# Numerator of a rational activation built from the denominator's square, in a convolution and FFN kernel

### What does this kernel compute?

```python
w = exp(weight_gen - max); w = w / (sum(w) + 1e-9)          # (4, 4096, 8 heads, 7 taps)
x[b, s, head] = sum_k w[b, s, head, k] * x_pad[b, s + k, head]   # (16384, 192)
h = x @ w_in                                                # (16384, 2048)
P = a[0] + a[1] * h + a[2] * h**2 + a[3] * h**3
Q = 1.0 + abs(b[0]) * abs(h) + abs(b[1]) * h**2
out = (P / (Q + 1e-6)) @ w_out                              # (16384, 192)
```

### Which lines change?

Writing s = b1 h^2 for the square that the denominator needs anyway, the numerator becomes, up to the factor a3/b1, (s + c1) h + c2 s + c0, with c0, c1 and c2 the coefficients a0, a1 and a2 scaled by b1/a3 or 1/a3. The factor a3/b1 is multiplied into w_out once, by GpSimd, before its first group. ScalarE no longer makes the linear step; it makes the square first and then the scaled absolute value, in all six groups, and all groups but the very last one add the two by the accumulating DMA. The last adds them on GpSimd. VectorE makes (s + c1) h from PSUM and then c2 s + that from SBUF. TensorE may overwrite the banks of h after the first of the two. Some small steps on [128, 1..3] tiles prepare the coefficients, with values too small held at 1e-18.

```diff
--- before.py
+++ after.py
@@ -41,8 +41,7 @@
 RING = 4
 GATE_RING = 3
 BETA_RING = 3
-POOL_GROUPS = ()
-DMA_GROUPS = (0, 2, 3, 5)
+LEAST = 1e-18
 BANK0, BANK1 = 2, 5
 XT0, XT1 = 4, 1
 FIRST_XT1 = 3
@@ -88,6 +87,8 @@
         coef = sb("coef", [P, 6])
         absb = sb("absb", [P, 2])
         root = sb("root", [P, 3])
+        poly = sb("poly", [P, 3])
+        lead = sb("lead", [P, 4])
         ident = sb("ident", [P, P])
         minus_ident = sb("minus_ident", [P, P])
         xwin = [sb(f"xwin{n}", [P, (TOK + HALO) * D]) for n in range(2)]
@@ -187,19 +188,18 @@
         xt_lo_ready = sem("xt_lo_ready")
         h_ready = sem("h_ready")
         abs_ready = sem("abs_ready")
-        lin_ready = sem("lin_ready")
-        beta_by_pool = sem("beta_by_pool")
-        square_ready = sem("square_ready")
-        q_by_dma = [sem(f"q_by_dma{n}") for n in range(len(DMA_GROUPS))]
+        q_by_dma = [sem(f"q_by_dma{n}") for n in range(GROUPS)]
+        b1_ready = sem("b1_ready")
+        lead_steps = sem("lead_steps")
+        poly_ready = sem("poly_ready")
+        wo_scaled = sem("wo_scaled")
         root_log = sem("root_log")
         root_guess = sem("root_guess")
         root_inverse = sem("root_inverse")
         root_twice = sem("root_twice")
         root_ready = sem("root_ready")
-        num2_ready = sem("num2_ready")
-        h_used = sem("h_used")
-        q_by_dve = sem("q_by_dve")
-        q_by_pool = sem("q_by_pool")
+        odd_ready = sem("odd_ready")
+        num_ready = sem("num_ready")
         ln_ready = sem("ln_ready")
         inv_q_ready = sem("inv_q_ready")
         last_q_by_pool = sem("last_q_by_pool")
@@ -220,27 +220,16 @@
 
             return 8 * s + (16 - 8 * parity)
 
-        def by_dma(t, q):
-
-            return q in DMA_GROUPS and not (isinstance(t, int) and t == TILES - 1 and q == GROUPS - 1)
+        def last_of_all(t, q):
+
+            return isinstance(t, int) and t == TILES - 1 and q == GROUPS - 1
 
         def wait_q(engine, t, q):
 
-            if isinstance(t, int) and t == TILES - 1 and q == GROUPS - 1:
+            if last_of_all(t, q):
                 engine.wait_ge(last_q_by_pool, 1)
-                return
-            if q in DMA_GROUPS:
-                engine.wait_ge(q_by_dma[DMA_GROUPS.index(q)], 16 * t + 16)
-                return
-            by_pool = q in POOL_GROUPS
-            per_tile = len(POOL_GROUPS) if by_pool else GROUPS - len(POOL_GROUPS) - len(DMA_GROUPS)
-            before = sum((n in POOL_GROUPS) == by_pool for n in range(q + 1) if n not in DMA_GROUPS)
-            engine.wait_ge(q_by_pool if by_pool else q_by_dve, per_tile * t + before)
-
-        def wait_beta(engine, t, q):
-
-            per_tile = GROUPS - len(DMA_GROUPS)
-            engine.wait_ge(beta_by_pool, per_tile * t + sum(n not in DMA_GROUPS for n in range(q + 1)))
+            else:
+                engine.wait_ge(q_by_dma[q], 16 * t + 16)
 
         EVACUATE_AT = LAG - 1
 
@@ -343,33 +332,20 @@
                 pool.wait_ge(x_loaded[s], after_dmas(s, s))
                 for n in range(CONV_STEPS):
                     conv_step(s, n, s, s * CONV_STEPS, DVE_HEADS if s == 0 else 0)
-            pool.wait_ge(coef_ready, 1)
-
-            def group(t, odd, q, first):
-
-                if by_dma(t, q):
-                    n = DMA_GROUPS.index(q)
-                    g = place(odd, q)
-                    pool.wait_ge(square_ready, len(DMA_GROUPS) * t + n + 1)
-                    pool.sem_inc(pool_passed, 1)
-                    pool.dma_start(slot(den, g), slot(beta, g), accum_op=ALU.add).then_inc(q_by_dma[n], 16)
-                    return
-                if not first or q >= BETA_RING:
-                    wait_q(pool, t if q >= BETA_RING else t - 1, (q - BETA_RING) % GROUPS)
+            pool.wait_ge(lead_steps, 6)
+            pool.wait_ge(wo_loaded, 16)
+            pool.tensor_scalar(wo[:, :, :], wo[:, :, :], lead[:, 0:1], lead[:, 2:3], ALU.mult,
+                               ALU.mult).then_inc(wo_scaled, 1)
+
+            def group(t, odd, q):
+
+                g = place(odd, q)
                 pool.wait_ge(abs_ready, GROUPS * t + q + 1)
                 pool.sem_inc(pool_passed, 1)
-                g = place(odd, q)
-                pool.tensor_scalar(slot(beta, g), slot(den, g), absb[:, 1:2], absb[:, 0:1],
-                                   ALU.mult, ALU.add).then_inc(beta_by_pool, 1)
-                if isinstance(t, int) and t == TILES - 1 and q == GROUPS - 1:
-                    pool.wait_ge(beta_by_pool, (GROUPS - len(DMA_GROUPS)) * TILES + 1)
-                    pool.tensor_tensor(slot(den, g), slot(den, g), slot(beta, g), ALU.mult).then_inc(last_q_by_pool, 1)
-
-            def product(t, odd, q):
-
-                wait_beta(pool, t, q)
-                g = place(odd, q)
-                pool.tensor_tensor(slot(den, g), slot(den, g), slot(beta, g), ALU.mult).then_inc(q_by_pool, 1)
+                if last_of_all(t, q):
+                    pool.tensor_tensor(slot(den, g), slot(den, g), slot(beta, g), ALU.add).then_inc(last_q_by_pool, 1)
+                else:
+                    pool.dma_start(slot(den, g), slot(beta, g), accum_op=ALU.add).then_inc(q_by_dma[q], 16)
 
 
             STEPS_OF = (range(0, 3), range(3, 5), range(5, 7), range(7, 9), range(9, 11), range(11, 13))
@@ -381,9 +357,7 @@
                 done = CONV_STEPS * (t + 2)
                 start = 1 if first else 0
                 for q in range(GROUPS):
-                    group(t, odd, q, first)
-                    if q in POOL_GROUPS:
-                        product(t, odd, q)
+                    group(t, odd, q)
                     if taps_ahead and q == 1:
                         pool.wait_ge(conv_steps, done)
                         pool.wait_ge(max_ready, t + 1)
@@ -436,7 +410,7 @@
                 tap_exp(taps[s], pre_exp)
             act.wait_ge(small_loaded, 2 * 16)
             act.activation(absb[:, :], coef[:, 4:6], ACT.Abs).then_inc(coef_ready, 1)
-            act.wait_ge(coef_ready, 1)
+            act.wait_ge(b1_ready, 1)
             act.activation(root[:, 0:1], absb[:, 1:2], ACT.Ln, bias=1e-30).then_inc(root_log, 1)
             act.wait_ge(root_log, 1)
             act.activation(root[:, 0:1], root[:, 0:1], ACT.Exp, scale=0.5).then_inc(root_guess, 1)
@@ -500,19 +474,14 @@
                     if not first or q >= RING:
                         act.wait_ge(gate_ready, i - RING + 1)
                     act.wait_ge(h_ready, i + 1)
-                    if by_dma(t, q):
-                        if first and q == DMA_GROUPS[0]:
-                            act.wait_ge(root_ready, 1)
-                        act.activation(slot(den, g), h_of(q), ACT.Abs, scale=absb[:, 0:1]).then_inc(abs_ready, 1)
-                        if not first or q >= BETA_RING:
-                            wait_q(act, t if q >= BETA_RING else t - 1, (q - BETA_RING) % GROUPS)
-                        act.activation(slot(beta, g), h_of(q), ACT.Square, scale=root[:, 2:3]).then_inc(square_ready, 1)
-                    else:
-                        act.activation(slot(den, g), h_of(q), ACT.Abs).then_inc(abs_ready, 1)
                     if first and q == 0:
+                        act.wait_ge(root_ready, 1)
                         act.wait_ge(wi_lo_ready, 2 * PIECES)
-                    act.activation(slot(num, g), h_of(q), ACT.Identity, scale=coef[:, 3:4],
-                                   bias=coef[:, 2:3]).then_inc(lin_ready, 1)
+                    if not first or q >= BETA_RING:
+                        wait_q(act, t if q >= BETA_RING else t - 1, (q - BETA_RING) % GROUPS)
+                        act.wait_ge(num_ready, i - BETA_RING + 1)
+                    act.activation(slot(beta, g), h_of(q), ACT.Square, scale=root[:, 2:3])
+                    act.activation(slot(den, g), h_of(q), ACT.Abs, scale=absb[:, 0:1]).then_inc(abs_ready, 1)
                     if first and q == FIRST_XT1 - 1:
                         hi_part1(t + 1, 1 - odd, ops[:, 0, :])
                     if q == EVACUATE_AT and not first:
@@ -605,7 +574,27 @@
             pre_softmax_start(1, 1)
             pre_softmax_end(0, 0)
             pre_softmax_end(1, 1)
+            dve.wait_ge(coef_ready, 1)
+            dve.tensor_scalar(absb[:, 1:2], absb[:, 1:2], LEAST, None, ALU.max).then_inc(b1_ready, 1)
             pre_conv()
+            dve.tensor_scalar(lead[:, 0:1], coef[:, 3:4], 0.0, 2.0, ALU.is_ge, ALU.mult).then_inc(lead_steps, 1)
+            dve.wait_ge(lead_steps, 1)
+            dve.scalar_tensor_tensor(lead[:, 1:2], lead[:, 0:1], -1.0, coef[:, 3:4], ALU.add,
+                                     ALU.mult).then_inc(lead_steps, 1)
+            dve.wait_ge(lead_steps, 2)
+            dve.tensor_scalar(lead[:, 1:2], lead[:, 1:2], LEAST, None, ALU.max).then_inc(lead_steps, 1)
+            dve.wait_ge(lead_steps, 3)
+            dve.scalar_tensor_tensor(lead[:, 0:1], lead[:, 0:1], -1.0, lead[:, 1:2], ALU.add,
```

(40 more changed lines are left out.)

### Where does the old version spend its time?

One profiled execution on the slowest core, in us unless ns is written; L12 is line 12 of the kernel. 1 busy time (PEld: TensorE's weight loads), 2 busy tenths in 40 slices (PEclk: granted clock), 3 DMA queues, 4 the chain that ended last, 5 costly groups with the idle time before them and its releaser, 6 DMA issues.

```text
span 1354.9 us, 19118 instructions
## 1 busy us (share of the span) xinstructions
PE 1313.9 (97%) x6944; PEld 1183.6 (87%) x6944; DVE 1179.1 (87%) x826; ACT 1266.8 (93%) x1042; POOL 1073.5 (79%) x675
## 2 busy tenths in 40 slices
PE   6399999999999999999999999999999999999998
PEld 3298999999999999999999999999999999999998
DVE  6478899889989888988998988988988988988876
ACT  4489999999999999999999999999999999999997
POOL 7777888888888888888888888888888888887422
PEclk9699999999999999999999999999999999999999
DMA  6344454464464464454465455455445446444332
GB/s 212 79 88 94 118 137 100 113 137 92 106 137 114 99 137 111 90 134 117 96 137 120 90 125 125 100 124 130 90 115 134 101 114 137 87 105 104 82 70 70
DMA packets 35710, 151.45 MB, mean 112 GB/s; under 512 B 3952, under 2 KB 10352, under 8 KB 35696
## 3 DMA queue, kind: packets, MB, share of 16 engines
q0 software_dynamic: 18288, 99.88, 37.4%
q1 hardware_dynamic: 17120, 51.39, 11.4%
q10 hardware_dynamic: 288, 0.00, 0.0%
HBM read 38.80 MB, written 12.58 MB: 38 GB/s over the span
## 4 chain that ended last, share of the span: by engine, by line
PE 89%; ACT 4%; POOL 3%; DMA 2%; issue 1%; DVE 1%; SPq 0%; POOLq 0%; ACTq 0%
PE ops L722 46%; PE hps L712 41%; DMA den<-beta 1%; POOL conv L337 1%; POOL prod L333 1%; PE hps L688 1%; ACT num L514 1%; PE hps L695 1%; ACT den L480 1%; ACT beta L509 1%; ACT den L506 1%; DMA xwin<-in_x_windows 1%; ACT den L483 1%; DVE num L645 0%; PE ops L789 0%
## 5 line engine op out<-in xcount | busy, mean ns | idle before, releaser
L722 PE MATMUL ops<-wo,gate 128*128 128x192 f32 x4072 | 695.6, 327 | 19.7 <-DVE xt_hl L601 17.1
L722 PEld LDWEIGHTS ops<-wo,gate 128*128 128x128 f32 x4072 | 674.1, 190 | 37.2 <-DVE xt_hl L601 17.6
L645 DVE TENSOR_TENSOR num<-num,hps 128x1536 f32<-128x1536 f32 (+1 forms) x192 | 301.4, 1570 | 136.6 <-ACT num L514 136.6
L337 POOL TENSOR_TENSOR conv<-conv,prod 128x768 f32<-128x768 f32 (+1 forms) x192 | 397.3, 2069 | 15.0
L629 DVE SCALAR_TENSOR_TENSOR gate<-num,coef,den 128x1536 f32<-128x1536 f32 x191 | 396.6, 2076 | 9.2 <-ACT den L483 8.2
L333 POOL TENSOR_TENSOR prod<-xwin,taps 128x768 f32<-128x768 f32 (+1 forms) x192 | 337.3, 1757 | 3.5
L648 DVE SCALAR_TENSOR_TENSOR num<-num,coef,hps 128x1536 f32<-128x1536 f32 (+1 forms) x192 | 314.3, 1637 | 6.8
L514 ACT ACTIVATE num<-hps,coef 128x1536 f32<-128x1536 f32 (+1 forms) x192 | 286.7, 1493 | 0.0
L480 ACT ACTIVATE den<-den 128x1536 f32<-128x1536 f32 x191 | 258.3, 1352 | 22.4 <-DMA den<-beta 22.4
L483 ACT ACTIVATE den<-den 128x1536 f32<-128x1536 f32 x191 | 257.4, 1348 | 5.1
L355 POOL DMA_DIRECT2D den<-beta x127 | 111.9, 881 | 186.2 <-ACT beta L509 170.8
(11 more groups left out here) (66 smaller groups left out, 751.2 us busy)
## 6 DMA issues: line engine op xcount, KB each, us to landing
den<-beta POOLq DMA_DIRECT2D x127, 768.0 KB, 5.8
xwin<-in_x_windows SPq DMA_DIRECT2D x32, 960.0 KB, 4.7
out<-out_sb SPq DMA_DIRECT2D x31, 384.0 KB, 5.8
taps_raw<-in_weight_gen SPq DMA_DIRECT2D x32, 112.0 KB, 5.5
num<-in_w_in SPq DMA_DIRECT2D x4, 512.0 KB, 9.8
wo<-in_w_out SPq DMA_DIRECT2D x1, 1536.0 KB, 14.4
out<-out_sb SPq DMA_DIRECT2D x2, 192.0 KB, 1.9
coef<-in_a ACTq DMA_DIRECT2D x1, 2.0 KB, 2.9
```

What stands on the lines that cost most here:

```text
L337: pool.tensor_tensor(conv[parity][:, cols], conv[parity][:, cols], prod[k % 2][:, cols], ALU.add).then_inc(conv_steps, 1)
L645: dve.tensor_tensor(slot(num, g), slot(num, g), h_of(q), ALU.mult).then_inc(num2_ready, 1)
L722: last = pe.matmul(ops[:, j // 2, (j % 2) * D:(j % 2 + 1) * D], gate[:, g % GATE_RING, n * COLS + j * P:n * COLS + (j + 1) * P], wo[:, c, ...
```

### How long did it take before?

| what | value |
|---|---|
| time, median of 3 runs | 1354.31 us (1353.77 to 1354.61) |
| the profiled execution | span 1354.9 us; it has no time of its own beside the three runs |
| PE busy (TensorE matmul) | 1313.9 us, 97% |
| ACT busy (ScalarE) | 1266.8 us, 93% |
| DVE busy (VectorE) | 1179.1 us, 87% |
| POOL busy (GpSimd) | 1073.5 us, 79% |
| chain that ended last | PE 89%, ACT 4%, POOL 3%, DMA 2% |
| longest wait of PE | 17.1 us, once, in tile 0, for xt_hl of VectorE (L601) |
| wait of PE for the gate | 1.3 us, once, near the end |
| den<-beta DMA | 127 issues of 768 KB, median 5.8 us from issue to landing |
| DMA engines, middle of the span | 50% busy, 114 GB/s |

### Did it help?

Run time went up by 0.95%.

The changed kernel takes 1367.26 us, the kernel before 1354.46 us beside it: ratio 1.0095, 95% interval 1.0081 to 1.0109. It is slower by 12.8 us; 1354.0 us, range 1351.2 to 1358.5 us, had been forecast.

The account below looks back on a forecast made before the run. TensorE was taken to bound the kernel between start and end, with nothing from the middle. Start -0.7 us and end -0.2 us made -0.9 us, plus 0.6 us for contention: 1354.0 us, range 1351.2 to 1358.5 us.

Parts of the forecast that it names:

- That TensorE bounds the middle and that its work does not change: Middle windows: TensorE busy 400.00 of 400.00 and 450.00 of 450.00 us, its matmuls left alone, so nothing gained there.
- That ScalarE gets 6 us less per tile: Tiles: ScalarE loses the linear step, gains a square on two short groups, about 6 us less per tile of 40.3 us.
- That VectorE stays near 36 us per tile: Tiles: VectorE drops the multiplication and short denominator products, gains an SBUF-only pass priced at 2415 ns; stays near 36 us.
- That GpSimd gets lighter: Tiles: GpSimd loses its short-group pass; the prediction gave no size.
- That no TensorE wait arises in the tiles, at 0.6 us for contention: Tiles: no TensorE wait expected; 0.6 us added for contention between the extra SBUF pass and GpSimd.
- The start, -0.7 us from three terms: Start: scaling w_out first +3.7 us, first denominator's transfer -2.9 us, group 2's linear step off the chain -1.5 us.
- The end, -0.2 us: End: TensorE waits 1.3 us for the next-to-last gate; the new order keeps most of that, -0.2 us.

### Why was the prediction wrong?

The main cause of the 12.8 us: the new second pass of the numerator reads two tiles from SBUF and none from PSUM, and while such a pass runs, VectorE and GpSimd's convolution hold each other up. With the two passes regrouped so that each reads h from PSUM, and as many passes and transfers as before, the kernel took 1352.9 us, ratio 0.9975 (0.9966 to 0.9985) to the kernel before, where the change as made took 1367.5 us on the same chip, ratio 1.0079 (1.0062 to 1.0095).

**That TensorE bounds the middle and that its work does not change: right, but not enough.** Its busy time in 850 us of the middle fell only from 850.0 to 845.8 us. But a bound holds only while the others keep up, and here one of them stopped doing so.

**That ScalarE gets 6 us less per tile: right.** It fell from 389.2 to 331.7 us in 400, 5.8 us per tile.

**That VectorE stays near 36 us per tile: the step that failed.** The prediction priced the new pass like the gate, the pass on SBUF alone that the kernel had, at 2415 ns. That mean was taken in a kernel with 8 such passes in a tile, two of them short products; the change has 12. The new pass took 2896 ns on a long group, against 1.82 us where GpSimd was idle, the gate of a short group rose from 1404 to 2014 ns, and the long gate stayed at 2407 ns. Over a tile that is 1.9 us for the four long new passes, 0.2 us for the two short ones and 1.2 us for the two short gates: VectorE went from 36.5 to 39.8 us of a tile of 40.37 us. With half of GpSimd's convolution left out, and VectorE's code untouched, the same pass took 2104 ns and the kernel 1354.5 us, ratio 0.9983 (0.9973 to 0.9993). The Trainium skill, page "SBUF — State Buffer", section "Who interferes with whom", says that a VectorE instruction with two SBUF inputs contends with a GpSimd instruction that reads SBUF, and that one with at most one SBUF input, outside what it calls the 2-port perf modes, does not. The trace agrees for the long passes: with h from PSUM as one input this form of instruction takes 1806 to 1815 ns in every kernel here, whatever GpSimd does.

**That GpSimd gets lighter: wrong in sign.** Only its dropped short pass was counted, about 2.6 us twice in a tile. Its convolution steps went from 2103 and 1783 ns to 2588 and 2275 ns, so that it went from 338 to 372 us in 400. Both engines pay for a collision.

**That no TensorE wait arises in the tiles, at 0.6 us for contention: wrong by about 11 us.** Without slack on VectorE, two things cost time: the three tile intervals after the start (2.5 us) and four later stalls (8.5 us). Over a tile before TensorE's waits at 532.6, 859.0 and 1265.9 us VectorE had no gap of over 0.5 us. About 1.8 us of the longest were not waiting but matmuls at the lower clock: the granted clock fell to 0.53 after TensorE had stood 2.69 us. Three of the four stalls come one to two tiles after a delay of 0.7 to 1.3 us that all these kernels have, where GpSimd issues its 61st and its 114th DMA; with both passes on PSUM, and before the change, no TensorE interval grew after it. That the delay sets them off is argued from this order and not shown. With the pass on SBUF alone in half of the columns VectorE was 97% busy, the middle had no stall, and the time was 1.0003 (0.9993 to 1.0013) of the kernel before. So the loss in the middle begins between 97 and 98.5% of VectorE's time and does not grow in step with the pass times.

**The start, -0.7 us from three terms: the terms right in kind, the sum within the scatter of a start.** Scaling w_out took 3.9 us on GpSimd (3.7 forecast). The first transfer of den then took 6.0 us instead of 9.9 (7.0 forecast): it started to move at 51.2 us, after the load of the x window had ended at 50.1 us. From the arrival of den to the last conversion of tile 1's x, ScalarE needed 1.5 us less, as forecast. The first transposes past it came 1.9 us earlier in one profile of the changed kernel and 0.7 us later in another, so no net gain is shown. Leaving the scaling out changed next to nothing: 1366.8 us, ratio 1.0084 (1.0065 to 1.0103); the transfer then again took 10.0 us.

**The end, -0.2 us: measured +0.5 us,** of the same kind: the last long pass on SBUF alone met GpSimd's final addition and took 3.37 us.

**The more obvious suspect, the 64 added transfers, is cleared.** Given to the kernel before without the rest, they cost 26 us, but through the squares that come with them on ScalarE, which was then busy 398 of 400 us and waited for transfers 18.7 us in all, no more than before. And the regrouped form keeps all of them.

Open are: why those two DMA issues are late; what sets off the fourth stall, 1.5 us near the end of the span, which has no late issue ahead of it and stands at the same place and length in three profiles; and why the undisturbed tile takes 40.37 us instead of 40.35 us, which makes 0.8 us in all.

### What carries over to other kernels?

A mean from the profile is the price of a pass in the company that it had. Before adding passes of a kind, find the instruction's time where the other engine is idle, count which passes read SBUF twice, and add the collisions to both engines. Among equal forms of a polynomial, take the one in which each pass reads one operand from PSUM; here that is worth 1% of the kernel at the same number of instructions (1352.9 against 1367.5 us). And where work on an in-order queue stands ahead of something that the first tiles wait for, see whether it can go behind: with GpSimd sending the first two denominators from within its convolution of tile 1, the kernel took 1343.2 us (ratio 0.9903, interval 0.9886 to 0.9919) where it took 1353.8 us with all else the same.

### What did the runs show of the hardware?

- Instructions on [128, 1] tiles are not free next to GpSimd. In the changed kernel's start, with GpSimd in its convolution, single columns with two tensor inputs took 0.47 to 1.39 us, those with one 0.14 to 0.20 us; one on two columns took 1.86 us. Three of the long ones (at 21.92, 23.43 and 24.86 us) ended within 0.1 us of the end of the GpSimd step that was running. In the form with these steps moved behind the first splits, a column with two tensor inputs that fell between two GpSimd steps took 0.14 us. These rows are of VectorE's timeline, with GpSimd's steps of the same time below:

```profile
21.73 0.16 DVE L585 TENSOR_SCALAR lead<-lead 128x1 f32<-128x1 f32 x1
21.92 1.28 DVE L587 SCALAR_TENSOR_TENSOR lead<-lead 128x1 f32<-128x1 f32 x1
...
23.43 1.39 DVE L594 TENSOR_TENSOR lead<-absb,lead 128x1 f32<-128x1 f32 x1
24.86 1.86 DVE L596 TENSOR_SCALAR poly<-coef,lead 128x2 f32<-128x2 f32 x1
...
21.64 1.55 POOL L322 TENSOR_TENSOR conv<-xwin,taps 128x768 f32<-128x768 f32 x1
23.27 1.54 POOL L322 TENSOR_TENSOR prod<-xwin,taps 128x768 f32<-128x768 f32 x1
24.89 1.80 POOL L326 TENSOR_TENSOR conv<-conv,prod 128x768 f32<-128x768 f32 x1
```

- GpSimd's 61st and 114th DMA issues come 0.7 to 1.4 us late in all ten profiles, with 127 or 191 issues in all, so it goes by their number and not by the time (462 us in one, 663 us in another). In five of them the 171st is late by 0.7 us as well.

- A VectorE that is 97% busy was still harmless here, and at 98.5% TensorE lost 9 to 10 us in the middle. Its busy time counts the time in which it and GpSimd hold each other up: the same pass is 1.82 us alone and 2.90 us beside the convolution.

- After a wait of TensorE of 2.69 us the granted clock was 0.53 for the next 2 us and 0.62 for 2 more (1.00 ahead of the wait and after that); after one of 2.68 us in another profile of the same kernel it stayed at 1.00.
